# First product of the second part in 9 chunks of 512 tokens that cross batches, in place of 8 batches of 576 tokens

### What does this kernel compute?

```
B, S, D, F = 8, 576, 512, 1024
h = maximum(x @ w_in, 0)                    # [B, S, F]
hp = h with one row of zeros before and behind, within each batch
conv_out[:, s] = sum(conv_w[k] * hp[:, s + k] for k in 0, 1, 2)
gate = 1 / (1 + exp(-conv_out))
y = (h * gate) @ w_out                      # [B, S, D]
```

### What was edited?

The tokens of all batches are laid one behind another, and the `h` product goes over them in 9 chunks of 512, each a single piece of 512 columns. A chunk from the second to the eighth contains one border between batches. In `hp` a zero column stands at that border (`gap`), so `relu`, `hi_hg` and `lo_hg` handle two pieces there, while `convolve`, `sigmoid` and `gate_h` run over both at once. `hp` now has a place for every feature tile, and GpSimd carries the last two columns of a tile to the front of it for the next chunk and writes the next zero column (`carry_edges`). Each chunk from the third on has the same order on TensorE: two `h` units, one `y` tile, four times.

```diff
-        def hg(h, par, f):
-            at = hg_at(h, f) + par * T
-            return split_arena[:, at:at + T]
+        def hg(h, c, f, columns):
+            token = c * BANK - 1 if columns.start == 1 else c * T
+            at = hg_at(h, f) + token % (2 * T)
+            return split_arena[:, at:at + columns.stop - columns.start]
...
-        xr2 = plain(UT_AT, DT, T)
-        xr2_first = plain(KN_AT, DT, T)
-        hp = plain(VG_AT, 2, T + 2)
-        cv = plain(VG_AT + 3 * F, 2, T)
-        gt = plain(1024, 2, T)
+        xr2 = plain(UT_AT, DT, BANK)
+        xr2_first = plain(KN_AT, DT, BANK)
+        NC = B * T // BANK
+        SHIFT = T - BANK
+        HPW = BANK + 4
+        HP_END = BANK + 3
+        HP_AT = KN_AT + DT * BANK
+        hp = plain(HP_AT, F2T, HPW)
+        cv = plain(HP_AT + F2T * HPW, 2, HPW)
+        gt = plain(1024, 2, HPW)
...
-        x1_dram = nc.dram_tensor("x1_dram", [B, D, T], F32, kind="Internal").ap()
+        x1_dram = nc.dram_tensor("x1_dram", [D, B * T], F32, kind="Internal").ap()
...
+        def gap(c):
+            return 2 + c * SHIFT
+        def h_parts(c):
+            return [p for p in (slice(2, gap(c)), slice(gap(c) + 1, HP_END)) if p.stop > p.start]
+        def hg_parts(c):
+            return [p for p in (slice(1, gap(c)), slice(gap(c) + 1, HP_END - 1)) if p.stop > p.start + 1]
+        def hg_range(c):
+            return hg_parts(c)[0].start, hg_parts(c)[-1].stop
+        def parts_to(u):
+            return sum(len(h_parts(c)) * min(F2T, u + 1 - c * F2T) for c in range(u // F2T + 1))
+        def tile_chunk(i):
+            return min((i + 1) // 4, NC - 1)
+        def first_of_chunk(i):
+            return i == 0 or tile_chunk(i) != tile_chunk(i - 1)
...
-                e.dma_start(x2_raw(b), x1_dram[b].rearrange("(a p) t -> p a t", p=P)).then_inc(x2_in, 16)
+                    e.wait_ge(x2_lo, DT * c)
+                e.dma_start(x2_raw(c), x1_dram[:, c * BANK:(c + 1) * BANK].rearrange("(a p) t -> p a t", p=P)).then_inc(x2_in, 16)
...
-            def h_unit(b, f):
-                if isinstance(b, int) and b == 0 and f < 2:
+            def h_unit(c, f):
+                u = c * F2T + f
+                if u < 2:
                     e.wait_ge(o_add, B * DT - 3 + f)
                 else:
-                    e.wait_ge(h_relu, b * F2T + f - 1)
+                    e.wait_ge(h_relu, parts_to(u - 2))
                 for d in range(DT):
                     if f == 0:
-                        if isinstance(b, int) and b == 0:
+                        if c == 0:
                             e.wait_ge(w2_lo, W2_OF[d] + 1)
-                        e.wait_ge(x2_lo, b * DT + d + 1)
-                    mm = both_halves(main_sets[f % 2], [w2in[h][:, d, f * P:(f + 1) * P] for h in (0, 1)],
-                                     [x2[h][:, d, :] for h in (0, 1)], d == 0, d == DT - 1)
+                        e.wait_ge(x2_lo, c * DT + d + 1)
+                    mm = three(main_sets[f % 2][:, 0, :], [w2in[h][:, d, f * P:(f + 1) * P] for h in (0, 1)],
+                               [x2[h][:, d, 0:BANK] for h in (0, 1)], d == 0, d == DT - 1)
                 mm.then_inc(h_done, 1)
...
-                    if t in (0, 4):
-                        e.wait_ge(hg_lo, (2 * k + t // 4) * F2T + f + 1)
+                    if first_of_chunk(i):
+                        e.wait_ge(hg_lo, parts_to(tile_chunk(i) * F2T + f))
...
             h_unit(0, F2T - 1)
             first_y(3)
-            y_part(0, 2, [0, 1, 2, 3])
+            y_part(2, [0, 1, 2, 3])
             first_y(4)
-            y_part(0, 2, [4])
+            y_part(2, [4])
             first_y(5)
             h_unit(1, 0)
             for f in range(6, F2T):
                 first_y(f)
-            for f in range(1, 4):
+            for f in range(1, F2T):
                 h_unit(1, f)
-            y_part(0, 2, list(range(5, F2T)))
-            for f in range(4, F2T):
-                h_unit(1, f)
-            y_tile(0, 3)
-            def odd_batch(b):
+            y_part(2, list(range(5, F2T)))
+            for c in range(2, NC):
                 for t in range(4):
-                    h_unit(b, 2 * t)
-                    h_unit(b, 2 * t + 1)
-                    y_tile(b // 2, t)
-            def even_batch(b):
-                h_unit(b, 0)
-                for t in range(4, YT):
-                    y_tile(b // 2 - 1, t)
-                    for f in range(2 * t - 7, min(2 * t - 5, F2T)):
-                        h_unit(b, f)
-            for b in range(2, B):
-                if b % 2:
-                    odd_batch(b)
-                else:
-                    even_batch(b)
-            for t in range(4, YT):
-                y_tile(B // 2 - 1, t)
+                    h_unit(c, 2 * t)
+                    h_unit(c, 2 * t + 1)
+                    y_tile(4 * c - 5 + t)
+            for i in range(4 * NC - 5, 4 * NC):
+                y_tile(i)
...
-            def relu(b, f):
-                e.wait_ge(h_done, b * F2T + f + 1)
-                if f >= 2 or not (isinstance(b, int) and b == 0):
-                    e.wait_ge(hg_full, b * F2T + f - 1)
-                dst = hp[:, f % 2, 1:T + 1].rearrange("p (a b) -> p a b", a=2)
-                e.activation(dst, main_sets[f % 2][:, :, 0:NH], ACT.Relu).then_inc(h_relu, 1)
-            def sigmoid(b, f):
-                e.wait_ge(h_conv, b * F2T + f + 1)
-                if f >= 2 or not (isinstance(b, int) and b == 0):
-                    e.wait_ge(hg_lo, b * F2T + f - 1)
-                e.activation(gt[:, f % 2, :], cv[:, f % 2, :], ACT.Sigmoid).then_inc(h_gate, 1)
-            def hi_hg(b, par, f):
-                e.wait_ge(hg_full, b * F2T + f + 1)
-                if f == 0 and b >= 2:
-                    e.wait_ge(y_done, b // 2 * YT if b % 2 else (b // 2 - 1) * YT + 5)
-                e.activation(hg(0, par, f), gt[:, f % 2, :], ACT.Identity).then_inc(hg_hi, 1)
-            def tile_steps(b, par, f):
+            def relu(c, f):
+                e.wait_ge(h_done, c * F2T + f + 1)
+                if c > 0:
+                    e.wait_ge(edges_cut, (c - 1) * F2T + f + 1)
+                for p in h_parts(c):
+                    skip = 2 if p.start == 2 else 3
+                    e.activation(hp[:, f, p], main_sets[f % 2][:, 0, p.start - skip:p.stop - skip],
+                                 ACT.Relu).then_inc(h_relu, 1)
+            def sigmoid(c, f):
+                u = c * F2T + f
+                e.wait_ge(h_conv, u + 1)
+                if u >= 2:
+                    e.wait_ge(hg_lo, parts_to(u - 2))
+                a, b = hg_range(c)
+                e.activation(gt[:, f % 2, a:b], cv[:, f % 2, a:b], ACT.Sigmoid).then_inc(h_gate, 1)
+            def hi_hg(c, f):
+                e.wait_ge(hg_full, c * F2T + f + 1)
+                if f == 0 and c >= 2:
+                    e.wait_ge(y_done, 4 * c - 5)
+                for p in hg_parts(c):
+                    e.activation(hg(0, c, f, p), gt[:, f % 2, p], ACT.Identity).then_inc(hg_hi, 1)
...
-                for s in range(2):
-                    for c in (0, T + 1):
-                        e.memset(hp[:, s, c:c + 1], 0.0).then_inc(edges_set, 1)
-                e.wait_ge(edges_set, 4)
-            def convolve(b, f):
-                c = 2 * (b * F2T + f)
-                h = hp[:, f % 2, :]
-                out = cv[:, f % 2, :]
-                e.wait_ge(h_relu, b * F2T + f + 1)
-                if f >= 2 or not (isinstance(b, int) and b == 0):
-                    e.wait_ge(h_gate, b * F2T + f - 1)
-                e.tensor_scalar(out, h[:, 1:T + 1], conv[:, f, 1:2], None, ALU.mult).then_inc(conv_chain, 1)
-                e.wait_ge(conv_chain, c + 1)
-                e.scalar_tensor_tensor(out=out, in0=h[:, 0:T], scalar=conv[:, f, 0:1], in1=out,
+                e.memset(hp[:, :, gap(0):gap(0) + 1], 0.0).then_inc(edges_set, 1)
+                e.wait_ge(edges_set, 1)
...
+            def convolve(c, f):
+                u = c * F2T + f
+                a, b = hg_range(c)
+                h = hp[:, f, :]
+                out = cv[:, f % 2, a:b]
+                e.wait_ge(h_relu, parts_to(u))
+                if u >= 2:
+                    e.wait_ge(h_gate, u - 1)
+                e.tensor_scalar(out, h[:, a:b], conv[:, f, 1:2], None, ALU.mult).then_inc(conv_chain, 1)
+                e.wait_ge(conv_chain, 2 * u + 1)
+                e.scalar_tensor_tensor(out=out, in0=h[:, a - 1:b - 1], scalar=conv[:, f, 0:1], in1=out,
                                        op0=ALU.mult, op1=ALU.add).then_inc(conv_chain, 1)
-                e.wait_ge(conv_chain, c + 2)
-                e.scalar_tensor_tensor(out=out, in0=h[:, 2:T + 2], scalar=conv[:, f, 2:3], in1=out,
+                e.wait_ge(conv_chain, 2 * u + 2)
+                e.scalar_tensor_tensor(out=out, in0=h[:, a + 1:b + 1], scalar=conv[:, f, 2:3], in1=out,
                                        op0=ALU.mult, op1=ALU.add).then_inc(h_conv, 1)
...
```

(177 more changed lines are left out.)

5 lines of the change are left out of this document (3 added, 2 removed).

### Where does the old version spend its time?

How to read it: one execution, slowest core, us unless ns; L and a number is a source line. 1 busy time by engine, 2 the same in 40 slices (tenths; PEclk the granted TensorE clock), 3 DMA queues, 4 the chain that set the end, 5 groups by cost and what they waited for, 6 DMA issues and landing times.

```text
span 908.5 us, 15155 instructions
## 1 busy us (share of the span) xinstructions
PE 893.4 (98%) x6132; PEld 831.5 (92%) x6132; DVE 617.7 (68%) x952; ACT 398.8 (44%) x593; POOL 368.5 (41%) x233
## 2 busy tenths in 40 slices
PE   6999999999999999999999999999999999999998
PEld 5799899999999999999999999999999999898986
DVE  7787948678596685875656797767575666757550
ACT  6653554535444445355254354534343343434331
POOL 6673575364572643737132133232232222232220
PEclk9999999999999999999999999999999999999999
DMA  9736673565554645543332202200202020200001
GB/s 299 215 87 232 188 218 116 145 211 177 155 181 135 204 133 154 165 144 83 114 112 75 101 3 86 69 31 12 88 13 87 24 76 24 76 24 24 24 35 47
DMA packets 60037, 99.59 MB, mean 110 GB/s; under 512 B 6720, under 2 KB 25408, under 8 KB 58304
## 3 DMA queue, kind: packets, MB, share of 16 engines
q1 hardware_dynamic: 55360, 89.20, 32.0%
q10 hardware_dynamic: 4608, 9.44, 2.8%
HBM read 78.46 MB, written 19.11 MB: 107 GB/s over the span
## 4 chain that ended last, share of the span: by engine, by line
PE 91%; DVE 3%; POOL 3%; issue 2%; ACT 1%; DMA 0%; POOLq 0%; DVEq 0%; ACTq 0%
PE psum L549 55%; PE psum L541 30%; PE psum L628 2%; PE psum L715 2%; PE psum L665 1%; POOL plain_arena L1839 1%; POOL plain_arena L1821 1%; PE psum L587 1%; POOL plain_arena L1882 0%; DVE split_arena L1571 0%; DMA plain_arena<-in_kT 0%; DVE split_arena L1563 0%; DVE plain_arena L1322 0%; DVE plain_arena L1470 0%; DVE plain_arena L1371 0%
## 5 line engine op out<-in xcount | busy, mean ns | idle before, releaser
L549 PE MATMUL psum<-split_arena 128*128 128x288 f32 x4032 | 555.9, 296 | 1.2 <-DVE split_arena L1456 0.5
L549 PEld LDWEIGHTS psum<-split_arena 128*128 128x128 f32 x4032 | 545.2, 189 | 8.0 <-issue 1.6
L541 PE MATMUL psum<-split_arena 128*128 128x512 f32 x1248 | 294.3, 390 | 0.2 <-DVE split_arena L1456 0.2
L541 PEld LDWEIGHTS psum<-split_arena 128*128 128x128 f32 x1248 | 230.6, 188 | 46.7 <-DVE split_arena L1456 0.6
L1961 POOL TENSOR_TENSOR plain_arena<-plain_arena 128x576 f32<-128x576 f32 x64 | 107.7, 1683 | 279.2 <-ACT plain_arena L1081 279.2
L1592 DVE SCALAR_TENSOR_TENSOR plain_arena<-plain_arena 128x576 f32<-128x576 f32 x64 | 96.2, 1503 | 2.3
L1587 DVE TENSOR_SCALAR plain_arena<-plain_arena 128x576 f32<-128x576 f32 x64 | 36.0, 563 | 86.7 <-ACT plain_arena L1075 86.7
L1075 ACT ACTIVATE plain_arena<-psum 128x576 f32<-128x576 f32 x64 | 41.7, 651 | 106.6 <-PE psum L549 68.9
L1871 POOL TENSOR_TENSOR plain_arena<-plain_arena 128x2 f32<-128x2 f32 (+1 forms) x24 | 20.4, 852 | 126.6 <-DVE plain_arena L1487 126.6
L1882 POOL TENSOR_TENSOR plain_arena<-plain_arena 128x576 f32<-128x576 f32 x32 | 48.9, 1529 | 52.2 <-DVE plain_arena L1526 52.2
L1081 ACT ACTIVATE plain_arena<-plain_arena 128x576 f32<-128x576 f32 x64 | 43.7, 683 | 42.6 <-DVE split_arena L1765 39.5
(11 more groups left out here) (107 smaller groups left out, 780.9 us busy)
## 6 DMA issues: line engine op xcount, KB each, us to landing
x_dram<-plain_arena ACTq DMA_DIRECT2D x32, 288.0 KB, 2.1
plain_arena<-x_dram SPq DMA_DIRECT2D x8, 1152.0 KB, 6.2
out_rows<-plain_arena SPq DMA_DIRECT2D x36, 256.0 KB, 2.0
plain_arena<-in_kT SPq DMA_DIRECT2D x7, 1152.0 KB, 5.2
plain_arena<-in_k SPq DMA_DIRECT2D x7, 1024.0 KB, 7.0
plain_arena<-in_v SPq DMA_DIRECT2D x28, 256.0 KB, 4.2
plain_arena<-in_q_heads SPq DMA_DIRECT2D x6, 1152.0 KB, 8.2
split_arena<-q_max_dram SPq DMA_DIRECT2D x12, 576.0 KB, 6.4
```

Source lines behind the costliest of these rows:

```text
L541: mm = e.matmul(out, stat[s], mov[m], start=first and n == 0, stop=last and n == 2, skip_group_check=True)
L549: mm = e.matmul(out[:, h, 0:NH], stat[s], mov[m][:, h * NH:(h + 1) * NH], start=first and n == 0, stop=last and n == 2, skip_group_check=True)
```

### How fast was the old version?

| what | value |
|---|---|
| median of 3 runs | 911.07 us |
| the profiled execution, its own time | 910.3 us |
| its span in the trace | 908.5 us |
| TensorE matmul busy (PE) | 893.4 us, 98%, 6132 instructions |
| VectorE busy (DVE) | 617.7 us, 68% |
| ScalarE busy (ACT) | 398.8 us, 44% |
| GpSimd busy (POOL) | 368.5 us, 41% |
| L549, matmuls of 288 columns, whole kernel | x4032, mean 296 ns |
| L541, matmuls of 512 columns, whole kernel | x1248, mean 390 ns |
| L1961, the gate on GpSimd, 128x576 | x64, mean 1683 ns |
| granted TensorE clock, mean | 0.998 |

### Faster or slower?

The edit hardly moved the run time (-0.15%).

| | before | after |
|---|---|---|
| median | 910.71 us (20 runs) | 909.1 us (20 runs) |
| ratio to before | | 0.9985, 95% interval 0.9979 to 0.9991 |
| span of the profiled execution | 908.5 us | 907.3 us |
| TensorE matmuls | 6132, busy 893.4 us | 5460, busy 887.2 us |
| VectorE busy | 617.7 us | 635.5 us |

The account below looks back on a forecast made before the run. The prediction took TensorE to bound the second part: 911.1 us before, less 7.6 us of matmul time, plus 2.0 us of TensorE waiting in the second chunk, gives 905.5 us, with a range from 903.0 to 909.5 us.

Parts of the forecast that it names:

- TensorE bounds the second part and its saving comes off the end: Second part: the chain that ended last is 91% PE, matmul runs follow without a gap, so TensorE savings shorten the kernel.
- The saving is 7.6 us: TensorE's h units: 64 of 3.19 us (204.2 us) become 72 of 2.73 us (196.6 us), 7.6 us less.
- Pieces at the borders and carried edges don't touch TensorE in the steady part: Steady part: second instructions at borders and GpSimd's edge carrying stay off TensorE's path, with 10.9 us for two feature tiles.
- VectorE needs about 3.5 us a feature tile and can't follow seven h units in a row: Second chunk: seven h units at 2.73 us outrun VectorE's 3.5 us, so it falls behind some 0.8 us a unit.
- 2 us of waiting, once: Second chunk: two PSUM sets absorb part of VectorE's lag; the rest is 2 us of TensorE waiting, once.
- The strongest way to the other side: GpSimd's added work and split pieces cost 1.2 us in each of 9 chunks, giving 916.3 us; slower had chance 0.06.
- Three rivals: From the follow-up runs, not the prediction: the clock, too short cover for splitting x, or x's place in the queue.

### Why the prediction missed: VectorE's lag in the first two chunks took back the gain

The main cause of the outcome: the change takes some 9 us off TensorE's work, but in the first two chunks TensorE then runs ahead of VectorE, and waiting and half clock give over 8 us of it back. VectorE needs 3.57 us for a feature tile and TensorE 2.73 us, because VectorE's third convolution step takes 1.68 us beside GpSimd's gate multiplication. With that multiplication cut to 8 columns in the first two chunks, which leaves out nearly all of the gated product there, the step takes 0.76 us, the cycle 2.72 us, TensorE never waits, and the kernel takes 900.60 us, 9.9 us less than before, where the change as it stands takes 909.1 us, 1.6 us less. The forecast of 905.5 us is 3.6 us too low. That it is no more is luck: it put the saving too low as well, and this error hides a part of the missed loss.

- **TensorE bounds the second part and its saving comes off the end: right for the steady part.** From the third chunk to the end the changed kernel has 1,464 matmuls in one run without a wait.
- **The saving is 7.6 us: low by about 1.4 us.** The forecast took 0.2275 us for a 512-column matmul from a `y` tile between runs of 288 columns. In one long stream it is 0.2267 us (1,716 matmuls in 389.14 us). So 64 x 3.19 + 36 x 5.46 = 400.7 us becomes 1,728 x 0.2267 = 391.7 us, 9.0 us less.
- **Pieces at the borders and carried edges don't touch TensorE in the steady part: right.** Nothing waits there. In the first two chunks they cost little: with both taken out there the kernel took 908.35 us, 0.8 us less than the change by the medians, with intervals that overlap, and the wait ahead of the third chunk shrank only from 3.90 to 3.55 us.
- **VectorE needs about 3.5 us a feature tile and can't follow seven h units in a row: right.** It measured 3.57 us, 0.84 us over TensorE's 2.73 us.
- **What is left of that is 2 us of waiting, once: the step that failed.** It was estimated without following it through the queues, and the clock was left out. The trace has 3.9 us ahead of the third chunk and 1.0 us ahead of the first `y` matmuls, which TensorE, after four shorter `h` units, reached at 517.4 us and VectorE's first result only at 518.3 us. And behind the 3.9 us of idleness the granted clock is 0.50, the lower level, until about 575 us: 11 matmuls in 4.6 us, where 20 belong. The forecast had no term for that. The run from there to the end takes 334.76 us, where 1,464 matmuls at the full rate take 332.0 us, so 2.7 us more. With some 0.6 us of short stops at the first `y` matmuls and the second chunk's start, 1.0 + 3.9 + 2.7 + 0.6 = 8.2 us. The whole is 8.6 us: the 1,716 matmuls from the second `h` unit to the end take 397.8 us, and 389.1 us with the narrow gate multiplication. In place of the forecast's -7.6 + 2.0 = -5.6 us the change thus has -9.0 + 8.6 = -0.4 us on this stretch; the spans differ by 1.2 us and the medians by 1.6 us. The other 0.8 us by the spans is of the size of short stops that the kernel before has of its own (24 matmuls of 288 columns at 541.28 us take 3.60 us in place of 3.35 us); they were not added up.
- **The strongest way to the other side was steady waiting of 1.2 us in each chunk: not seen.** All the waiting stands in the first two chunks, ahead of the alternation of two units and a tile, which gives VectorE 5.4 us a feature tile.

Three rivals fell. With matmuls put into the idle time the wait stayed and the clock did not fall: 908.18 us and a span 1.4 us shorter, so the half clock is a consequence of the wait and not the cause of the outcome. With 15 matmuls held back to cover the splitting of `x` as before the change, the kernel took 908.79 us and TensorE waited 5.6 us in all, only at other places. With the splitting of `x` moved ahead in the queues, at the same work, it took 906.33 us: so 2.8 of the 8.5 us, about a third of the loss, can be had back by order alone, and 1.16 us of waiting then appears at the next result that VectorE makes.

The third step waits for GpSimd rather than running slowly: cut to 8 columns it took 1.15 us beside the gate multiplication and 0.23 us alone. The Trainium skill, "SBUF — State Buffer", section "Who interferes with whom", states that a VectorE instruction with two inputs in SBUF contends with a GpSimd instruction that reads SBUF; its section "SBUF: two separate sides" states that the one that starts first holds the shared ports for the whole instruction and the other is fully blocked. This step has two such inputs, and the trace agrees: in the changed kernel it begins at 562.74 while the multiplication runs from 562.32 to 563.86, and ends 0.56 us behind it, at 564.42. Alone it takes 0.75 us, so 0.19 us of it is not spent behind the multiplication. At 8 columns the same difference comes out: the step ended 0.03 us behind the multiplication (560.36 and 560.33) and takes 0.23 us alone. Why these 0.2 us are not held up is open.

The 9.9 us that the kernel with the narrow gate multiplication gains on the kernel before is a difference of medians. Between the two profiled executions it is 908.5 - 899.4 = 9.1 us, next to the 9.0 us of matmul prices. No run keeps all of the work and avoids the contention, so 900.60 us shows the cause and not a time that the kernel can reach.

### What carries over to other kernels?

When a change makes the bounding engine's unit shorter, compare the new unit time with the cycle of each engine behind it, stretch by stretch, with contended durations: the steady part had 5.4 us to 3.57 us, but the first two chunks 2.73 us to 3.57 us. A lag of 0.8 us a unit is not absorbed by two buffers for long; follow it to the first result that must cross every queue, here the next chunk's input, and add what the clock takes after the idle time. Here moving filler work about didn't help while another engine was short; moving the late product ahead in that engine's queue gave 2.8 us, and taking the contention away gave the most, though here it was taken away only by leaving work out.

### What did the runs show of the hardware?

- An 8-column VectorE step with two SBUF inputs took 1.15 us beside a GpSimd multiplication and 0.23 us alone, so narrowing VectorE's side of the pair from 513 to 8 columns took only 0.53 us off the step's 1.68 us. Narrowing GpSimd's side brought the full step to 0.76 us.
- One stop of 3.9 us was followed by some 5.5 us at half clock. With three stops of 1.36, 1.28 and 1.82 us in 19 us, the last two 1.65 us of matmuls apart, half clock came as well, though none was longer than 1.9 us. Two further waits of 0.56 and 0.58 us left it at 1.00.
- A stream of 128x512 matmuls costs 0.2267 us each and a unit of 24 of 288 columns 3.19 us, 0.133 us each: 224 columns less take off only 0.094 us.
